# Attention, routed experts and a dense product on one core: padded inputs, the last product by output channel, and ScalarE's queue for early transfers

## The edit

Three things. First, the host lays alpha (with ones in the padded lanes, a zero ahead of each segment and one behind the last), q and k (with zeros) out over all 128 partitions, so each is one transfer with no fill ahead of it; the fills of `state`, `ones` and `zero_row` move from VectorE to GpSimd, and that of `x_t` goes. Second, the last dense product makes 3 blocks of 128 output channels by 512 tokens, in place of 4 blocks of 128 tokens by 384 channels; the output is stored by channel and turned on the host. Third, the 6 early weight pieces and the zero fills are issued by ScalarE, in its own queue, at fixed units; GpSimd splits the pieces two units later. Buffers are aligned to 64 bytes in place of 32.

```diff
 # SyncE
-                for r in range(2):
-                    sp.dma_start(al_t[r * HALF:r * HALF + D, i % QD, 0:RUN].rearrange(
-                        "p (n t) -> p n t", n=NP)[:, :, 1:SEG], alpha[b, c, r]).then_inc(alpha_in[i % QD], 16)
+                sp.dma_start(al_t[:, i % QD, :], alpha[b, c]).then_inc(alpha_in[i % QD], 16)
 ...
-                for r in range(2):
-                    sp.dma_start(qk_t[r * HALF:r * HALF + D, i % QD, :, :, :], qk[b, c, r]).then_inc(
-                        qk_in[i % QD], 16)
+                sp.dma_start(qk_t[:, i % QD, :, :, :], qk[b, c]).then_inc(qk_in[i % QD], 16)
 ...
-            sp.wait_ge(pads, 4)
             load_unit(0)
             load_unit(1)
             sp.dma_start(gates[:], gate_cols).then_inc(gates_in, 16)
-            for n in range(WO):
-                load_stage(n)
-            sp.wait_ge(zeroed, 4)
             for i in range(2, U):
                 load_unit(i)
-                if i % B == 0 and i >= 2 * B:
-                    c = i // B
-                    sp.dma_start(padded[(c - 2) * PADS:(c - 1) * PADS, :, :].rearrange("t p n -> p t n"),
-                                 zero_row[:].unsqueeze(1).to_broadcast([P, PADS, DM])).then_inc(pad_out, 16)
-                if i % 3 == 2 and WO <= i // 3 + 1 < FIRST:
-                    load_stage(i // 3 + 1)
 # SyncE, store of a group
-                for b in range(GT):
-                    sp.wait_ge((o_even, o_odd)[b % 2], 2 * g + b // 2 + 1)
-                    sp.dma_start(out.rearrange("(b s) n -> b s n", b=B)[b, bass.ds(g * P, P), :],
-                                 o_sb[:, b, :]).then_inc(result_out[b], 16)
+                for m in range(KC):
+                    ...
+                    sp.dma_start(out[bass.ds(g * KC + m, 1), :, :].rearrange("o p n -> p (o n)"),
+                                 o_sb[:, m, :]).then_inc(result_out[m], 16)
 # GpSimd
+            g.memset(state[:], 0.0).then_inc(zeroed, 1)
             pool.wait_ge(consts0, 3)
 ...
+            g.memset(ones[:], 1.0).then_inc(zeroed, 1)
+            g.memset(zero_row[:], 0.0).then_inc(zeroed, 1)
 ...
-            third_step = [3 + 3 * n for n in range(FIRST)]
+            third_step = [5 + 3 * n for n in range(FIRST)]
 # TensorE, last product of a group
-                for b in range(GT):
+                for m in range(KC):
 ...
-                    split_product(ps_out[b][:, 0:DM], lambda x, c: c_r[:, x, c, b * P:(b + 1) * P],
-                                  lambda x, c: wp[:, x, c, :], FC, before_block if b == 0 else None).then_inc(
+                    split_product(ps_out[m][:, :], lambda x, c: wp[:, x, c, m * P:(m + 1) * P],
+                                  lambda x, c: c_r[:, x, c, :], FC, before_block if m == 0 else None).then_inc(
                                       o_made, 1)
 # ScalarE
+            def early_piece(n):
+                wait(act, stage_used, n - STAGES + 1)
+                act.dma_start(stage[:, n % STAGES, :], stream[n]).then_inc(stage_in[n % STAGES], 16)
+
+            def fill_with_zeros(t):
+                act.dma_start(padded[t * PADS:(t + 1) * PADS, :, :].rearrange("t p n -> p t n"),
+                              zero_row[:].unsqueeze(1).to_broadcast([P, PADS, DM])).then_inc(pad_out, 16)
+
+            act.wait_ge(zeroed, 3)
             for i in range(U):
                 unit(i)
                 if i > 0:
                     keep(i - 1)
                     turned(i - 1)
+                if i % 3 == 1 and i // 3 < FIRST:
+                    early_piece(i // 3)
+                if i % 4 == 3 and 2 <= i // 4:
+                    fill_with_zeros(i // 4 - 2)
 # ScalarE, results: o_sb blocks 0 and 2 (before 0 and 2 of 4), VectorE: block 1 (before 1 and 3)
 # VectorE
-            d.memset(zero_row[:], 0.0).then_inc(zeroed, 1)
-            d.memset(al_t[:, :, :], 1.0).then_inc(held, 1)
             d.memset(fresh[:, :], 0.0).then_inc(held, 1)
             d.memset(seed[:, :], 0.0).then_inc(pads, 1)
-            d.memset(qk_t[:, :, :, :, :], 0.0).then_inc(pads, 1)
-            dve.wait_ge(held, 2)
-
-            d.memset(al_t[:, :, 0:RUN + 1:SEG], 0.0).then_inc(pads, 1)
+            dve.wait_ge(held, 1)
             d.memset(fresh[:, 0:RUN + 1:SEG], 1.0).then_inc(pads, 1)
-            d.memset(ones[:], 1.0).then_inc(zeroed, 1)
-            d.memset(state[:], 0.0).then_inc(zeroed, 1)
-            d.memset(x_t[:], 0.0).then_inc(zeroed, 1)
 # host
-    def by_channel(a):
-        return a.reshape(B, H // 2, 2, CH, P, D).transpose(0, 3, 2, 5, 1, 4)
+    def by_channel(a, value):
+        a = a.reshape(B, H // 2, 2, CH, P, D).transpose(0, 3, 2, 5, 1, 4)
+        a = np.pad(a, [(0, 0), (0, 0), (0, 0), (0, HALF - D), (0, 0), (0, 0)], constant_values=value)
+        return a.reshape(B, CH, P, H // 2, P)
```

More of the change, by code:

```diff
@@ L56, in build @@
     with ExitStack() as ctx:
-        base = [nc.sbuf_base + 31 & ~31]
+        base = [nc.sbuf_base + 63 & ~63]
         def at(name, shape, dt, offset=None):
@@ L65, in at @@
             if offset is None:
-                base[0] = where + (size + 31 & ~31)
+                base[0] = where + (size + 63 & ~63)
             return nc.alloc_sbuf_tensor_at(name, shape, dt, offset=where)
@@ L76, in region @@
                     size *= n
-                offset += size + 31 & ~31
+                offset += size + 63 & ~63
             assert offset <= limit, (name, offset)
@@ L98, in build @@
         assert U * DM <= 4 * WCOLS
-        wp_at = nc.sbuf_usable_end - 2 * 4 * FC * DM & ~31
+        wp_at = nc.sbuf_usable_end - 2 * 4 * FC * DM & ~63
         wp = at("wp", [P, 2, FC, DM], F32R, wp_at)
@@ L130, in build @@
             ("xd", [P, GT, DM], F32), ("xdt", [P, 2, KC, GN], F32R), ("a_sb", [P, 2, GN], F32),
-            ("c_sb", [P, 2, GN], F32), ("o_sb", [P, GT, DM], F32))
+            ("c_sb", [P, 2, GN], F32), ("o_sb", [P, KC, GN], F32))
         c_r = nc.alloc_sbuf_tensor_at("c_r", [P, 2, FC, GN], F32R, offset=base[0] - 4 * 4 * WCOLS)
@@ L144, in build @@
         ps_x, ps_h, ps_t, ps_o = bank[0], bank[1:3], bank[3:5], bank[5]
-        ps_dx, ps_ab, ps_out = bank[0:3], bank[3:7], [bank[7], bank[0], bank[1], bank[2]]
+        ps_dx, ps_ab, ps_out = bank[0:3], bank[3:7], [bank[7], bank[0], bank[1]]
         def sem(name):
@@ L158, in build @@
         scattered, x_in, y_out = sem("scattered"), sem("x_in"), sem("y_out")
-        gathered, result_out = [sem(f"gathered{b}") for b in range(GT)], [sem(f"result_out{b}") for b in range(GT)]
+        gathered, result_out = [sem(f"gathered{b}") for b in range(GT)], [sem(f"result_out{m}") for m in range(KC)]
         held = sem("held")
@@ L241, in store @@
             def store(g):
-                for b in range(GT):
-                    sp.wait_ge((o_even, o_odd)[b % 2], 2 * g + b // 2 + 1)
-                    sp.dma_start(out.rearrange("(b s) n -> b s n", b=B)[b, bass.ds(g * P, P), :],
-                                 o_sb[:, b, :]).then_inc(result_out[b], 16)
+                for m in range(KC):
+                    if m % 2 == 0:
+                        sp.wait_ge(o_even, 2 * g + m // 2 + 1)
+                    else:
+                        sp.wait_ge(o_odd, g + 1)
+                    sp.dma_start(out[bass.ds(g * KC + m, 1), :, :].rearrange("o p n -> p (o n)"),
+                                 o_sb[:, m, :]).then_inc(result_out[m], 16)
             with sp.Fori(0, CH) as g:
                 store(g)
-            for b in range(GT):
-                sp.wait_ge(result_out[b], 16 * CH)
+            for m in range(KC):
+                sp.wait_ge(result_out[m], 16 * CH)
         @block.gpsimd
@@ L444, in _ @@
             pe.wait_ge(consts, 7)
-            pe.wait_ge(pads, 4)
-            pe.wait_ge(zeroed, 4)
             for i in range(U):
@@ L557, in turn_group @@
                 wait(pe, o_even, 2 * (g - 1))
-                wait(pe, o_odd, 2 * (g - 1))
+                wait(pe, o_odd, g - 1)
                 for b in range(GT):
@@ L584, in before_block @@
                     pe.wait_ge(c_low, FC * g + c + 1)
-                for b in range(GT):
-                    if b == 0:
+                for m in range(KC):
+                    if m == 0:
                         wait(pe, o_even, 2 * g)
                     else:
-                        pe.wait_ge(d_low, KC * (g + 1 if more else g) + b)
-                        wait(pe, o_odd, 2 * g)
-                    split_product(ps_out[b][:, 0:DM], lambda x, c: c_r[:, x, c, b * P:(b + 1) * P],
-                                  lambda x, c: wp[:, x, c, :], FC, before_block if b == 0 else None).then_inc(
+                        pe.wait_ge(d_low, KC * (g + 1 if more else g) + m)
+                        wait(pe, o_odd, g)
+                    split_product(ps_out[m][:, :], lambda x, c: wp[:, x, c, m * P:(m + 1) * P],
+                                  lambda x, c: c_r[:, x, c, :], FC, before_block if m == 0 else None).then_inc(
```

(34 more changed lines are left out.)

## The computation

```python
def _attn_ref(q, k, v, alpha):            # q: (4, 8, 768, 48)
    for t in range(S):
        state = alpha[:, :, t, :, None] * state + np.einsum('bhd,bhe->bhde', k[:, :, t], v[:, :, t])
        y[:, :, t] = np.einsum('bhd,bhde->bhe', q[:, :, t], state)

def _moe_ref(x, w_gate, w_output_gate, w1, w2):       # x: (3072, 384), 8 experts, F = 1024
    logits = x @ w_gate
    e_idx = np.argmax(logits, axis=1)
    ...                                               # gate_w: softmax of the chosen logit
    for e in range(E):
        mask = e_idx == e
        h = np.maximum(x[mask] @ w1[e], 0.0)
        out[mask] = gate_w[mask, None] * eom[mask, e, None] * (h @ w2[e])

def _moe2_ref(x, w1, w2, w3, w_out):                  # 384 -> 1024 -> 1024 -> 384
    return (((x @ w1) * (x @ w2)) @ w3 @ w_out).astype(np.float32)
```

## Baseline

| what | before |
|---|---|
| time, median of 3 (lowest to highest) | 857.48 us (856.27 to 859.99) |
| the profiled execution: its own time / its span | 859.17 us / 857.4 us |
| mean granted PE clock | 0.976 |
| PE busy | 803.6 us (94%) |
| VectorE / ScalarE / GpSimd busy | 349.7 / 226.0 / 268.7 us |
| chain that ended last, by engine | PE 89%, issue 3%, POOL 3%, DMA 2%, DVE 2%, ACT 1% |
| PE idle before its first matmul, for VectorE's qhat | 14.0 us |
| PE idle before scores (L395), put down to issue | 4.5 us in 5 waits, longest 1.5 |
| DVE idle before the scan (L778) for the alpha load, 14 to 172 us | 5.3 us in 3 waits, longest 2.2 |
| transfers | 115.96 MB, mean 135 GB/s |

### One profiled run, no edit

The page is one execution under the profiler, slowest core; times in us unless marked ns, Lnnn a source line. Parts: engine busy times, 40 slices in busy tenths (PEclk is TensorE's granted clock), DMA queues, the critical chain, the costliest instruction groups (busy, mean ns, idle before and its releaser), DMA issues.

```text
span 857.4 us, 14184 instructions
## 1 busy us (share of the span) xinstructions
PE 803.6 (94%) x4815; PEld 730.2 (85%) x4816; DVE 349.7 (41%) x563; ACT 226.0 (26%) x428; POOL 268.7 (31%) x198
## 2 busy tenths in 40 slices
PE   3999999989499999999999997699999999999998
PEld 2998899979389999999999997489888898988988
DVE  7998999774022222222222221242332323233131
ACT  1433334323022222222222221121221212223130
POOL 1465566317630626653525630310000101000000
PEclk9999999989699999999999999699999999999999
DMA  6779988537651858876648720210010111000101
GB/s 176 206 225 237 256 239 229 170 121 242 205 199 37 268 164 263 267 230 231 216 160 279 245 72 28 74 37 28 20 37 28 37 37 37 18 18 0 37 0 37
DMA packets 53521, 115.96 MB, mean 135 GB/s; under 512 B 5616, under 2 KB 33008, under 8 KB 53488
## 3 DMA queue, kind: packets, MB, share of 16 engines
q1 hardware_dynamic: 30032, 60.85, 24.8%
q0 software_dynamic: 13664, 39.33, 14.2%
q10 hardware_dynamic: 9792, 15.34, 5.7%
HBM read 63.79 MB, written 21.82 MB: 100 GB/s over the span
## 4 chain that ended last, share of the span: by engine, by line
PE 89%; issue 3%; POOL 3%; DMA 2%; DVE 2%; ACT 1%; SPq 0%; POOLq 0%; ACTq 0%; DVEq 0%
PE bank L467 65%; PE bank L412 5%; PE bank L395 3%; PE bank L414 3%; PE bank L518 3%; PE bank L432 3%; POOL sorted_x L358 2%; PE bank L424 2%; PE bank L400 2%; PE bank L492 1%; DMA xn<-sorted_x 1%; PE bank L441 1%; PE bank L562 1%; DMA qk_t<-in_qk 0%; DMA xd<-sorted_y,slot 0%
## 5 line engine op out<-in xcount | busy, mean ns | idle before, releaser
L467 PE MATMUL bank<-xdt,wt 128*128 128x512 f32 x864 | 200.4, 393 | 1.5 <-DVE xdt L970 1.5
L467 PEld LDWEIGHTS bank<-xdt,wt 128*128 128x128 f32 x864 | 163.2, 190 | 35.4 <-issue 1.9
L467 PE MATMUL bank<-wt,ht_r 128*128 x744 | 138.8, 341 | 2.4 <-DVE ht_r L839 2.4
L467 PE MATMUL bank<-wt,xt_r 128*128 x558 | 136.8, 399 | 2.0 <-DVE xt_r L934 1.4
L467 PEld LDWEIGHTS bank<-wt,ht_r 128*128 128x128 f32 x744 | 129.8, 190 | 2.9 <-issue 2.8
L322 POOL TENSOR_TENSOR wt<-stage,wt 128x1536 fp32r<-128x1536 f32 x32 | 112.0, 3502 | 52.2 <-DMA wt<-stage 51.9
L467 PEld LDWEIGHTS bank<-wt,xt_r 128*128 128x128 f32 x558 | 103.8, 191 | 23.2 <-issue 2.6
L467 PE MATMUL bank<-wp,c_r 128*128 128x384 f32 x576 | 102.7, 339 | 0.0
L467 PEld LDWEIGHTS bank<-wp,c_r 128*128 128x128 f32 x576 | 101.9, 188 | 0.5
L839 DVE TENSOR_TENSOR ht_r<-bank,ht_r 128x512 fp32r<-128x512 f32 x62 | 39.9, 685 | 127.1 <-ACT ht_r L644 127.1
L379 POOL DMA_INDIRECT xd<-sorted_y,slot x24 | 24.4, 1016 | 200.9 <-PE bank L562 112.2
(11 more groups left out here) (113 smaller groups left out, 872.3 us busy)
## 6 DMA issues: line engine op xcount, KB each, us to landing
stage<-in_stream SPq DMA_DIRECT2D x38, 768.0 KB, 5.3
wt<-stage POOLq DMA_DIRECT2D x36, 768.0 KB, 6.2
qk_t<-in_qk SPq DMA_DIRECT2D x48, 192.0 KB, 5.4
sorted_x<-zero_row SPq DMA_DIRECT2D x4, 1536.0 KB, 6.8
xn<-sorted_x ACTq DMA_DIRECT2D x31, 192.0 KB, 2.4
sorted_y<-yn ACTq DMA_DIRECT2D x31, 192.0 KB, 1.9
al_t<-in_alpha SPq DMA_DIRECT2D x48, 96.0 KB, 5.2
v_nat<-in_v SPq DMA_DIRECT2D x24, 192.0 KB, 2.8
```

The costliest lines, as they stand in the source:

```text
L467: last = t.matmul(dst, lhsT=left(l, c), rhs=right(r, c), start=c == 0 and (l, r) == (HI, HI), stop=c == blocks - 1 and l == LO)
```

## Measured

Change in run time: -1.4%.

The changed kernel takes 846.78 us (median of 4, 846.34 to 847.30), the kernel before 858.74 us (median of 4, 856.27 to 863.26): a ratio of 0.9861, with a 95% interval of 0.9826 to 0.9897, so 12 us or 1.4% faster. The profiled execution took 847.13 us, its span is 845.4 us, where the one of before had 857.4.

What follows compares the result with a forecast made beforehand. PE was taken to bound both the recurrence (busy 56.37 of 60 us, VectorE close behind) and the dense layer. Terms: 857.5 - 4.8 + 0.3 - 5 - 1 + 1 = 848 us, range 843.5 to 853.5.

Steps and rivals of the forecast that it cites:

- The start: Start of the kernel: first alpha load, with no fill ahead, leaves near 0.8 us; PE starts near 9.1, 5 us saved.
- The third unit's wait for alpha behind two weight pieces: Recurrence: the two weight pieces no longer sit ahead of unit 2's loads, whose scan waited; 1 us saved.
- Contention from larger loads: Recurrence: q, k, alpha and v grow from 768 to about 970 KB a unit at DMA share 0.96; 1 us lost.
- The strongest way to the other side: Recurrence: DMA share 0.96 is real saturation; 200 KB more costs 0.8 us in some 22 units, 18 us, giving about 865 us.
- The last product: Dense layer: 72 matmuls of 512 columns take 16.3 us, not 17.12; 0.8 us saved in each of 6 groups, 4.8 us.
- The end, a larger last copy and store: End of the kernel: the final copy and store become a third larger; 0.3 us lost.

## Afterwards

### Why the time came out as predicted, though three steps did not

Predicted were 848 us in a range of 843.5 to 853.5; measured were 846.8. The kernel got faster because of the recurrence: 9.7 of the 12.0 us between the profiled executions lie ahead of its last unit. 5.0 us come from the earlier start. 3.3 us come from units that no longer wait for a late alpha load, and 1.4 us from one unit that in the execution of before ran in part at the lower clock level.

- **The start, said to save 5 us by loading alpha with no fill ahead of it: right in its mechanism, with one cost missed.** PE's first matmul moved from 14.02 to 8.07 us. Alpha was issued at 0.83 instead of 5.74 us, and the scan started at 3.95 instead of 9.34. It no longer waited for the load but for GpSimd's last fill, which the prediction had put at about the same moment (4.4 us). From the scan to PE it took 4.1 us, where 4.7 had been counted. Missed was that ScalarE's new wait at the head of its program pushes its table load of 1.28 us from 0.82 to 10.23 us, onto the chain; with that wait moved further down, the load was back at 0.83 us and the second unit's scores came 1.27 us earlier. The Trainium skill, "ScalarE: Activation LUTs", section "What ACT_TABLE_LOAD costs", states about 1283 ns for this load; the trace agrees with 1.28 us.
- **The third unit's wait for alpha behind two weight pieces, said to be worth 1 us: the wait went, and was worth 0.7 us.** Its scan no longer stands 2.2 us for alpha. With the queue alone changed, the fourth unit's scores came at 30.82 us instead of 33.5, though PE started no earlier; but only 0.7 us of that are the load. The other 2.0 us are matmuls that came at full rate sooner in that execution. In the changed kernel the two steps together bring the fourth unit's scores 5.0 us earlier, where 6 were promised: PE's start brings 6.0 and the third unit 0.7, the table load takes 1.3 and slow first matmuls 0.4.
- **Contention from larger loads, said to cost 1 us: the step that failed most, in sign.** From the fourth to the last unit the kernel gained 4.7 us. The prediction took the DMA share of 0.96 for load on the engines, and asked what 26% more bytes would add to it. The share fell to 0.81 with 264 instead of 248 GB/s, and PE's waits ahead of the scores fell from 4.5 us to none. The late loads had been there in the profile of before (three waits of the scan for alpha, 5.3 us, and five waits of PE), and the prediction read only the first of them as removable. Two parts of the change take them away, the layout more than the queue. With pieces and fills back on SyncE's queue and the new layout kept, the scan waited 1.0 us, and the units took 1.3 us longer than in the changed kernel; with the queue alone changed, it still waited 3.6 us, and the units took 2.4 us longer. In the medians these kernels took 850.7 us (846.8 for the changed one) and 855.5 us (857.0 for the one before, timed beside it). Of the 3.9 us in the first pair the traces put 1.3 on the queue. 1.4 of the 4.7 us are not shown to be loads: one unit before ran at a granted clock of 0.54 for 3.7 us, without a wait. The Trainium skill, "DMA: Bandwidth & Descriptors", section "Queues, rings and completion order", says that a DMA engine takes turns between the queues that have work, a packet at a time. The median landing of alpha while the recurrence runs, 5.2 us before and 3.6 us with the queue alone changed, agrees with that; the loads of v, in the same queue as alpha, went from 2.7 to 3.6 us.
- **The strongest way to the other side, 18 us lost to saturation, did not come.** Most units take 6.40 us with 962 KB each, as they did with 768 KB.
- **The last product, 72 matmuls of 512 columns a group in place of 96 of 384, said to save 4.8 us: mis-sized.** The dense stage became 1.0 us shorter. Two terms of the sum were wrong. The old product was costed at 17.12 us for 96 matmuls, the length of a timeline row; its blocks really recur every 4.24 us, so it took 16.96. The Trainium skill, "Perfetto Trace Analysis", section "Tensor Engine Instruction (MATMUL, LD_WEIGHTS)", says that the profiler estimates the end of a TensorE instruction and does not observe it; here the row is 0.16 us longer than the spacing says, once a group. The larger error was the rate of the new one: it was costed by the blocks of the products ahead of it (18 matmuls of 512 columns every 4.08 us), 226.7 ns a matmul, and runs at 232.5. Of 0.8 us a group 0.22 is left by these spacings, and the group period fell by 0.15. A kernel in which each block read other operands showed that only weights read from `wp`, the buffer of the last product's weights, are slow, and with the same weights copied to another place the product took 16.48 us instead of 16.90. With only the product undone the dense stage took 311.8 us instead of 311.5, while the median was 2.9 us higher, at 849.6 us; the difference of the medians is not explained.
- **The end, a larger last copy and store, said to cost 0.3 us: it cost nothing.** PE's chain ended 3.4 us ahead of the end of the span before, 3.3 us after.

So the sum came out within 1.3 us by luck: its terms miss to both sides. It promised 9.5 us, the traces show 12.0. The start and the third unit brought 1.0 us less than the 6 promised, the loads 5.7 us more than promised, the product with its end 3.5 us less. The last 1.3 us lie in the routing and the experts, which the prediction left out: PE there stood 1.1 us for a second token load in the execution of before and not in that of the changed kernel. A variant of the changed kernel stood for it too (1.3 us), so this is scatter and no gain. What stays open is the scatter between executions of one kernel, 9.8 us over 16 runs of the one before and 1.0 us over 4 of the changed one, and with it how much of each part's trace difference is in the medians. Part of it is seen: the moment from which PE's matmuls are fast lay between 17 and 23 us in seven of the eight traces.

### What to carry to other kernels

Before costing more bytes, find who waits for which transfer: small loads that a scan needs at once should not stand behind transfers of a megabyte in one queue, and should move in few long rows, which did more here than the queue; and the first load should stand behind no fill. A busy share of the DMA engines near 1 need not be a limit: here it fell while more bytes a second were moved. Two traces of different kernels can also differ by the stretches at PE's lower clock level, so these are compared before a difference is put down to the change. Cost a matmul by the spacing of what ends its blocks, not by the length of a row, and by the operand buffers it will really read. A wait put at the head of an engine's program also moves what the compiler placed there, such as a table load.

### What the runs showed of the hardware

- Where the weights lie matters. With weights read from a buffer at bytes 204,736 to 229,312 of each partition, matmuls of 512 columns came every 232.5 ns; read from bytes 20,288 on, with the same values, or from `wt` at bytes 63,296 to 161,600, every 227 ns. Whether it is the top of the memory or something else about that place wasn't tried.
- A granted clock of 1.00 at the start of a profile is no measurement here. The first unit's 16 score matmuls took 2.08 us in every trace, and those of nearly all units from the third on 1.09 to 1.16 us, though the profile gives 1.00 for the first 20 us. The traces' own record of the clock begins only at 22.6 us in the kernel before, at 18.7 us in the changed one and at 17.6 us with the queue alone changed, and the matmuls became fast within 1 us of these moments. PE had been idle until its first matmul, and its start 6.0 us earlier bought 5.0 us at the fourth unit.
- Fewer and larger packets go with a lower busy share of the DMA engines. While the recurrence ran, 21,750 packets carried 33.4 MB before and 14,895 carried 37.6 MB after. In 60 us of it the new layout of the loads moved 264 GB/s at a busy share of 0.81 (285 GB/s at 0.84 with the old queue), the old layout 248 GB/s at 0.96 (225 GB/s at 0.88 with the new queue). Whether the size of the packets is the reason wasn't tried by itself.
